# Order of the mixed steps changed, and the low part of a tile's x made by VectorE there

**Profile.** How to read it: one execution, slowest core, us unless ns; L and a number is a source line. 1 busy time by engine, 2 the same in 40 slices (tenths; PEclk the granted TensorE clock), 3 DMA queues, 4 the chain that set the end, 5 groups by cost and what they waited for, 6 DMA issues and landing times.

```text
span 847.2 us, 15414 instructions
## 1 busy us (share of the span) xinstructions
PE 819.4 (97%) x5704; PEld 687.9 (81%) x5704; DVE 601.2 (71%) x1457; ACT 466.2 (55%) x965; POOL 38.9 (5%) x47
## 2 busy tenths in 40 slices
PE   6888899999999999999999999999999999999998
PEld 3556677777777777877889999999999999999997
DVE  7988777777777775488565777688667678666654
ACT  7988466666656554464444454574444456444443
POOL 1000000000000000121000000000000000000000
PEclk9999899999999999999999999999999999999999
DMA  6352011111111000100214111013111113111002
GB/s 218 90 183 76 16 54 54 53 52 39 54 53 47 25 25 15 51 1 0 75 51 148 52 50 48 28 50 125 50 51 50 28 48 124 51 51 50 26 1 75
DMA packets 67034, 49.51 MB, mean 58 GB/s; under 512 B 9360, under 2 KB 57488, under 8 KB 66960
## 3 DMA queue, kind: packets, MB, share of 16 engines
q1 hardware_dynamic: 66960, 48.53, 19.2%
HBM read 43.79 MB, written 4.72 MB: 57 GB/s over the span
## 4 chain that ended last, share of the span: by engine, by line
PE 90%; DVE 5%; issue 2%; ACT 2%; DMA 0%; POOL 0%; SPq 0%; DVEq 0%; ACTq 0%
PE m_bk L1405 10%; PE tt_bk L1535 10%; PE tt_bk L1533 10%; PE tt_bk L1534 10%; PE s_bk L1429 7%; PE s_bk L1275 4%; PE tt_bk L1334 4%; PE o_bk L1342 4%; PE o_bk L1429 4%; PE s_bk L1585 3%; PE s_bk L1586 3%; PE s_bk L1584 3%; PE m_bk L1585 2%; PE m_bk L1586 2%; PE s_bk L1405 2%
## 5 line engine op out<-in xcount | busy, mean ns | idle before, releaser
L1535 PE MATMUL tt_bk<-xc_hi,wc_lo 128*128 128x384 f32 x476 | 160.1, 336 | 0.0
L1533 PE MATMUL tt_bk<-xc_hi,wc_hi 128*128 128x384 f32 x476 | 160.0, 336 | 0.0
L1534 PE MATMUL tt_bk<-xc_lo,wc_hi 128*128 128x384 f32 x476 | 159.9, 336 | 0.0
L588 ACT ACTIVATE p_nat<-p_nat,negmax 128x512 f32<-128x512 f32 (+2 forms) x144 | 83.0, 578 | 58.2 <-DVE negmax L900 58.1
L1120 DVE TENSOR_TENSOR wc_lo<-wc_raw,wc_hi 128x768 fp32r<-128x768 f32 x72 | 78.3, 1088 | 31.8 <-ACT wc_hi L653 31.8
L1533 PEld LDWEIGHTS tt_bk<-xc_hi,wc_hi 128*128 128x128 f32 x476 | 89.5, 188 | 6.1
L1534 PEld LDWEIGHTS tt_bk<-xc_lo,wc_hi 128*128 128x128 f32 x476 | 89.4, 188 | 6.1
L1535 PEld LDWEIGHTS tt_bk<-xc_hi,wc_lo 128*128 128x128 f32 x476 | 89.4, 188 | 0.0
L900 DVE CUSTOM_DVE_ANT_0 p_nat<-s_bk,mask 128x384 f32<-128x384 f32 (+2 forms) x124 | 54.9, 489 | 21.7 <-PE s_bk L1275 21.3
L653 ACT CAST wc_hi<-wc_raw 128x768 fp32r<-128x768 f32 x72 | 64.4, 945 | 3.1 <-DVE wc_raw L1114 3.1
L1334 PE MATMUL tt_bk<-ident,p_nat 128*128 128x128 f32 x400 | 56.6, 277 | 8.1 <-ACT pT L595 7.9
(11 more groups left out here) (215 smaller groups left out, 1786.8 us busy)
## 6 DMA issues: line engine op xcount, KB each, us to landing
wc_raw<-in_moe_w_val SPq DMA_DIRECT2D x36, 256.0 KB, 3.0
wc_raw<-in_moe_w_gate SPq DMA_DIRECT2D x36, 256.0 KB, 3.4
qkT<-in_q SPq DMA_DIRECT2D x16, 288.0 KB, 2.8
qkT<-in_k SPq DMA_DIRECT2D x16, 288.0 KB, 3.3
v_raw<-in_v SPq DMA_DIRECT2D x16, 256.0 KB, 2.7
out<-o_sb SPq DMA_DIRECT2D x15, 256.0 KB, 2.8
w_raw<-in_moe_w_out SPq DMA_DIRECT2D x12, 256.0 KB, 5.0
turned<-in_k SPq DMA_DIRECT2D x32, 72.0 KB
```

What stands on the lines that cost most here:

```text
L588: nc.scalar.activation(p_tile(g, tile), p_tile(g, tile), ACT.Exp, bias=negmax[:, n:n + 1], scale=-1.0, accum_out=den[:, n:n + 1]).then_inc ...
L1533: mm(o, hi[:, k, c, :], xc_hi[:, j, c, :], start=start and c == 0, stop=False, skip_group_check=True)
L1534: mm(o, hi[:, k, c, :], xc_lo[:, j, c, :], start=False, stop=False, skip_group_check=True)
L1535: last = mm(o, lo[:, k, c, :], xc_hi[:, j, c, :], start=False, stop=c == 1, skip_group_check=True)
```

**Starting point.**

- median time: 849.36 us
- the profiled execution: time, span: 849.21 us, 847.2 us
- TensorE busy: 819.4 us (97%)
- VectorE / ScalarE / GpSimd busy: 601.2 (71%) / 466.2 (55%) / 38.9 us (5%)
- chain that ended last: PE 90%, DVE 5%, issue 2%, ACT 2%
- TensorE busy, 110 to 150 us and 200 to 300 us: 40.00 of 40 us, 100.00 of 100 us
- TensorE, 90 to 100 us: busy 6.88 us, granted clock 0.66
- `moe_hidden(0)`: wait ahead of it, its start: 1.17 us, 72.08 us
- `x_lo`, GpSimd, 18 times: 1.265 to 1.924 us, median 1.548 us

**Reference program.**

```python
scores = where(causal, -1e9, q @ k.T / 8);  a = exp(scores - max);  a /= a.sum(-1) + 1e-9
q_p = phi(q);  mem = (q_p @ M_prev) / (q_p @ z_prev + 1e-6)
attn = g * mem + (1 - g) * (a @ v)            # g = sigmoid(beta)
h = x @ w_in;  solu = h * softmax(h)
x = (solu - mean) / sqrt(var + 1e-6) * g_ln @ w_out
out = (sigmoid(x @ w_gate) * (x @ w_val)) @ w_out2
```

**Patch.** In the mixed steps `x_lo` is made by VectorE: at the end of the step ahead, or, for tiles 0 and 4, in front of `scale_memory`. The first two maxima and exponentials of pair 6 move from the start of step t = 1 to the end of step t = 0. In t = 1 the third batch of normalization (`normalize(g-1, 2)`) moves behind the low part of the layer norm and two units of maxima. In the last mixed step (g = 16, t = 11) `weighted(14)` moves ahead of the two sets of transposes, and the copies of ScalarE and VectorE are reordered to match. The small tables made at the start need 6 fewer gate operations and 4 fewer copies (of wider shape). Tiles 13 to 17 keep GpSimd's `x_lo`.

```diff
--- before.py
+++ after.py
@@ -551,12 +551,9 @@
                 nc.gpsimd.tensor_tensor(st[:, 6:7], st[:, 5:6], half[:, :], ALU.pow).then_inc(rstd_ok, 1)
 
             def step(g):
-                if g >= M0:
-                    rstd(g - M0)
-                if g >= M0 - 1:
-                    split_x(g - M0 + 1)
-
-            for g in range(PAIRS + 1):
+                rstd(g - M0)
+
+            for g in range(M0, PAIRS + 1):
                 step(g)
 
             split_x(T_END + 2)
@@ -772,13 +769,13 @@
                     split_w2(f)
 
             def step(g, t):
-                if g < PAIRS:
+                if t != 1 and g < PAIRS:
                     exp_tile(g, 0)
                     exp_tile(g, 1)
-                if t > 1:
+                if t > 1 and g < PAIRS:
                     moe_ln(t - 1)
                 keep_both(g - 2)
-                if t == 1:
+                if t == 1 or g == PAIRS:
                     moe_ln(t - 1)
                 if t in OWN:
                     moe_x(t, x_done(t))
@@ -800,6 +797,9 @@
                 if t == 0:
                     keep_pt(g - 1, 6)
                 moe_square(t)
+                if t == 0:
+                    exp_tile(g + 1, 0)
+                    exp_tile(g + 1, 1)
                 if t:
                     keep_pt(g - 1, 6)
                 if t and g < PAIRS:
@@ -870,14 +870,16 @@
                 last = nc.vector.memset(p_nat[b][:, p_at[TAIL_TILE] + S:P_COLS], 0.0)
             last.then_inc(zeros, 1)
             dve.wait_ge(gates_e, 1)
-            for b in range(B):
-                nc.vector.tensor_scalar(inv_g[:, b * H:(b + 1) * H], gate_e[:, 0, :], 1.0, None, ALU.add)
-                last = nc.vector.tensor_scalar(inv_1g[:, b * H:(b + 1) * H], gate_e[:, 1, :], 1.0, None, ALU.add)
+            for to, k in ((inv_g, 0), (inv_1g, 1)):
+                last = nc.vector.tensor_scalar(to[:, :].rearrange("p (b h) -> p b h", b=B),
+                                               gate_e[:, k, :].unsqueeze(1).broadcast_to([P, B, H]), 1.0, None, ALU.add)
             last.then_inc(gates, 1)
             dve.wait_ge(gates, 1)
-            for n, (h, _) in enumerate(order):
-                if h < BOTH:
-                    nc.vector.tensor_copy(loc_tab[:, :, n], inv_1g[:, h:HEADS:2])
+            by_head = inv_1g[:, :].rearrange("p (q h) -> p q h", h=2)
+            for n in range(0, NB - 1, 2):
+                h = order[n][0]
+                of = by_head if h != order[n + 1][0] else by_head[:, :, h:h + 1].broadcast_to([P, PAIRS, 2])
+                nc.vector.tensor_copy(loc_tab[:, :, n:n + 2], of)
             for h in range(2):
                 r = slice(h * D, h * D + D)
                 last = nc.vector.tensor_copy(loc_tab[r, :, order.index(TAIL_TILE)], inv_1g[r, h:HEADS:2])
@@ -953,6 +955,11 @@
                 nc.vector.scalar_tensor_tensor(out=w2_lo[:, f:f + 1, :], in0=w2_stage(f), scalar=g_col[:, f:f + 1],
                                                in1=w2_hi[:, f:f + 1, :].bitcast(F32), op0=ALU.mult,
                                                op1=ALU.subtract).then_inc(w2_lo_ok, 1)
+
+            def split_x(t):
+                dve.wait_ge(x_hi_ok, t + 1)
+                nc.vector.tensor_tensor(x_lo[:, :, :], xT[:, :, bass.ds(t * P, P)],
+                                        x_hi[:, :, :].bitcast(F32), ALU.subtract).then_inc(x_lo_ok, 1)
 
             def moe_max(t, even=False):
                 dve.wait_ge(h_ready, t + 1)
@@ -1027,20 +1034,27 @@
                 normalize(g, 0)
 
             def step(g, t):
-                if g < PAIRS:
+                if t != 1 and g < PAIRS:
                     unit_max(g, 0)
                     unit_max(g, 1)
-                if t > 1:
+                if t > 1 and g < PAIRS:
                     moe_store_x(t - 2)
                 normalize(g - 1, 1)
-                if t > 1:
+                if t > 1 and g < PAIRS:
                     moe_ln_low(t - 1)
-                normalize(g - 1, 2)
-                if t == 1:
+                if t != 1:
+                    normalize(g - 1, 2)
+                if g == PAIRS:
+                    moe_store_x(t - 2)
+                if t == 1 or g == PAIRS:
                     moe_ln_low(t - 1)
                 if g < PAIRS:
                     unit_max(g, 2)
                     unit_max(g, 3)
+                if t in OWN:
+                    split_x(t)
+                if t == 1:
+                    normalize(g - 1, 2)
                 scale_memory(g - 1, 0)
                 scale_memory(g - 1, 1)
                 if g < PAIRS:
@@ -1063,12 +1077,17 @@
                     split_w2(W2_LO_TILE[g][1])
                 moe_rows(t)
                 moe_stats(t)
+                if t == 0:
+                    unit_max(g + 1, 0)
+                    unit_max(g + 1, 1)
                 if t == 1:
                     split_w2(W2_LO_TILE[g][2])
                 if t and g < PAIRS:
                     unit_max(g, 6)
                 moe_var(t)
                 moe_norm(t)
+                if t + 1 not in OWN:
+                    split_x(t + 1)
 
             dve.wait_ge(gates, 2)
             for g in range(M0):
@@ -1458,6 +1477,9 @@
             def step(g, t):
                 if g < PAIRS:
                     scores(g, 0)
+                if g == PAIRS:
+                    pe.wait_ge(u_ok, t)
+                    weighted(g - 2)
                 if t > 1:
                     moe_out_t(t - 2)
                 if t:
@@ -1467,7 +1489,8 @@
                     moe_transpose(t - 1)
                 elif t == 1:
                     pe.wait_ge(u_ok, t)
-                weighted(g - 2)
+                if g < PAIRS:
+                    weighted(g - 2)
                 if t == 1:
                     moe_transpose(t - 1)
                 wait(pe, yt_ok, t - 1)
```

**Outcome.** Change in run time: -0.35%.

The changed kernel takes 845.72 us (median of 10 runs, 845.13 to 846.04), the kernel before, run beside it, 848.98 us (10 runs, 846.68 to 849.87). The ratio is 0.9965, with a 95% interval of 0.9956 to 0.9973: 3.3 us less. The profiled execution took 845.13 us (before: 849.21), its span is 843.4 us (before: 847.2).

The account below looks back on a forecast made before the run. TensorE was taken to set the time in the mixed steps, with gains only from its few waits. Terms 2.3 + 1.3 + 0.5 + 0.3 - 0.6 - 0.6 = 3.2 us off 849.4 gave 846.2 us, within 843.8 to 848.4.

Parts of the forecast that it names:

- The saved wait: Start of t = 1, TensorE's waits for `u_moe` and `ln_lo`: memory product near 91.1 us instead of 93.39, 2.3 us saved.
- VectorE's wait for the high part of x: At t = 1, VectorE waits for `x_hi`, pushed back by early exponentials; in the bad case this eats the gain there.
- The clock term: Behind the t = 1 wait: a shorter wait may leave the clock full, returning 2.7 us; half counted, 1.3 us.
- Two losses: Tile 4's `x_lo` behind VectorE's maxima, 0.6 us or more; t = 11's memory product behind transposes, casts and `ln_lo`, net 0.6 us.
- One term: Start of the kernel, small tables made with fewer operations: may give 0.3 us.
- Tile 0's earlier low part: Tile 0's `x_lo`, made by VectorE, should land 0.5 us earlier.
- the sum of 3.2 us: Whole kernel: 2.3 + 1.3 + 0.5 + 0.3 - 0.6 - 0.6 = 3.2 us saved of 849.4.
- the 1.9 counted: All terms but the clock's 1.3 us: 2.3, 0.5 and 0.3 us gained, 0.6 and 0.6 us lost.
- the rival explanation for the whole gain: Experiments' rival: GpSimd beside VectorE was the main cost; `x_lo` on VectorE alone brings most of 3.3 us; no chance given.

**Why the prediction was right.**

The forecast was 846.2 us, between 843.8 and 848.4, and faster by over 0.2% with a chance of 0.74. Measured: 845.72 us against 848.98.

**The main cause is the order of work around one wait.** At the start of the second mixed step TensorE stood 0.89 us and then 3.12 us, waiting for the scaled rows and for the low part of the layer norm of tile 0, and its clock fell. After the change the two waits are 0.34 and 1.33 us and the clock stays full. The reordering of VectorE's and ScalarE's lists around this place alone, with every low part of x left on GpSimd, brings 4.4 us (844.09 us against 848.46). Making the low part of x on VectorE alone brings nothing in the medians (848.66 us).

**The saved wait was sized right.** The prediction put 2.3 us on it: the two early maxima fit into VectorE's idle time, the third normalization batch leaves the path. From the first products of tile 0 to those of tile 1 the distance fell by 2.89 us, of which 0.57 us is the memory product in between at full instead of low clock (1.38 to 0.81 us): 2.32 us. VectorE's wait for the high part of x, which the prediction feared here, was under 0.1 us.

**The clock term was 2.7 us, counted by half.** In the profile before, the granted clock was 0.66 from 90 to 100 us and the first 12 products of tile 1 took 5.08 us; after, 1.00 and 2.94 us. That is 2.14 us and, with the memory product, 2.71. All of it came back in the profiled pair. With VectorE held up on purpose in the changed kernel, a wait of 2.53 us left the clock full (2.98 us for the 12 products) and one of 3.72 us did not (4.54 us). The medians moved by 3.3 us and the profiled executions by 4.1. All but the clock made 1.4 us of that, so about 1.9 us of the 2.7 show in the medians, where 1.3 were counted. The reason seems to be that the kernel before doesn't always pay: 15 of its 71 executions took only 846.4 to 846.7 us, which is the profiled 849.21 us less the 2.7, and their mean clock was 0.998 where it is on record, the highest of all. That the clock stayed full behind the wait in these is likely and not shown, since none was profiled. Against them the change saves under 1 us. Counting the term by half was a hedge between the two outcomes, no forecast of either.

**Two losses were seen, and were larger than counted.** VectorE's low part of tile 4's x stands behind its maxima: 0.86 us of new wait, counted as 0.6; the maxima's end at 167.4 us and the 0.69 us that the subtraction takes, against GpSimd's end at 167.18 us, give 0.9. Given back to GpSimd for that tile alone, the kernel takes 844.45 us, 1.3 us less, of which the profile shows 0.9 us between the products of tile 2 and of tile 5. In the last mixed step the weighting of v came ahead of the transposes; the 0.68 us wait for the copy of y went, and 1.61 us behind the low part of the layer norm came: 0.94 us lost, counted as 0.6. With the old order the kernel takes 844.55 us.

**One term did not show.** 0.3 us were counted for fewer operations in the start tables. With the old tables the changed kernel takes 845.47 us against 845.72: with the new ones VectorE stands 0.64 us idle ahead of its first maximum, until TensorE's first scores come, which themselves wait 4.4 us for the load of k. Tile 0's earlier low part, counted as 0.5 us, gave 0.5 us (TensorE's wait ahead of it fell from 1.17 to 0.68 us).

So the sum of 3.2 us met the measured 3.3 us with errors that cancel, and that it came so close is luck. The clock gave more than the 1.3 us counted: about 0.6 us more in the medians, 1.4 us more in the profiled pair. Everything else gave 0.5 us less than the 1.9 counted: the two losses took 0.6 us more, the start gave 0.1 us instead of 0.3, and a term that was not counted brought 0.2 to 0.3 us, since the device time is 1.8 us over the profiled span instead of 2.0.

**GpSimd beside VectorE** was the rival explanation for the whole gain. It holds VectorE up: the scaling of 128x1024 took 1.80 us beside GpSimd's subtraction and 0.81 us without, four normalizations 2.17 and 1.14 us. The Trainium skill says in "GPSIMD Engine Reference", section "Specifications", that GpSimd's SBUF interfaces are shared with VectorE and contend with it for some forms of instruction; the trace agrees, with about 1 us for one subtraction of 1.3 us. But who begins first matters. In the kernel before the scaling was held up twice up to the end of the mixed steps: for tile 0, where GpSimd began 0.03 us ahead of it, and for tile 11 (1.58 us), where GpSimd began 0.26 us ahead; the latter cost TensorE nothing, tile 11 to 12 being 18.93 us before and after. In nine steps between, t = 11 among them, GpSimd began 0.4 us behind the scaling, and then the scaling kept its 0.81 us and GpSimd's subtraction took 1.54 to 1.56 (start us, us, kernel before):

```profile
86.27 1.28 POOL L546 TENSOR_TENSOR x_lo<-xT,x_hi 128x512 fp32r<-128x512 f32 x1 [0.38 <-ACT x_hi L616]
...
320.45 0.81 DVE L996 TENSOR_SCALAR u_moe<-u_moe,st 128x1024 f32<-128x1024 f32 x1
...
320.84 1.54 POOL L546 TENSOR_TENSOR x_lo<-xT,x_hi 128x512 fp32r<-128x512 f32 x1 [0.80 <-ACT x_hi L616]
```

As for its worth at tile 0, the same subtraction on VectorE takes 0.69 us of the same path, and from tile 5 to tile 10, with GpSimd or without, the kernel takes 115.83 us: VectorE has idle time there, and TensorE has none.

**What to carry to other kernels.**

- Where one engine is full, price a change at the few places where that engine waits, and follow each wait to the last thing that it waits for. Of the thirteen moved subtractions those of tiles 5 to 10 changed nothing; one gained half a microsecond and one cost 0.9 us, because of what stood ahead of it in VectorE's list.
- A wait on TensorE can cost more than its length. Here 1.8 us less of waiting for one semaphore brought 2.7 us more behind it through the clock, in the profiled pair. And such a cost need not come in every execution: look at all times of a kernel, and not only at its profile.
- An operation moved ahead in an in-order list pushes all behind it. Tile 4's subtraction between VectorE's maxima gained 0.7 us at its own wait, with a batch of normalization out of its way, and lost 0.4 us by the next tile; the layer norm's low part ahead of the second batch gained 0.4 us and lost 1.2 us at waits up to 9 us later. The best version (843.29 us) keeps the reordering around the long wait, leaves tile 4's low part on GpSimd, and in the last step only has TensorE transpose the layer norm's rows ahead of y.

**What the runs showed of the hardware.**

- TensorE's granted clock stayed full behind waits of 1.3, 1.5, 2.5 and 2.9 us at the start of the second mixed step (12 products in 2.94 to 2.99 us) and was low behind waits of 3.1, 3.6 and 3.7 us (5.08, 4.55 and 4.54 us), in one profile each. At the low level products of 128x512 began every 0.43 us, at full every 0.23 us. The Trainium skill, page "TensorE: Matmul & The Clock Gate", section "What's actually happening", has the two levels at 1.2 and 2.4 GHz; the trace agrees: 512 columns in 0.43 us are 1.2 GHz, and the 0.23 us at full are a little over the 0.21 us that its 2.4 GHz would give, an estimate from that figure.
- The cost of the low clock differed between profiles: 2.1 us on those products where a wait of 0.9 us had come shortly ahead of the long one, 1.6 us in the two kernels where the wait ahead was at most 0.32 us. Where the wait of 0.9 us had come, the clock was low already for the memory product at the end of the 3.1 us (1.38 us); behind 3.6 and 3.7 us that product still ran at full (0.81 us) and the clock was low only behind it. So the length of the one wait doesn't decide alone. Whether the earlier wait is the reason was not tried.
- GpSimd's subtraction of 128x512 took 1.26 to 1.30 us at its shortest and 1.55 us in most of the mixed steps; VectorE's took 0.69 us. VectorE's scaling was held up (1.80 and 1.58 us instead of 0.81) where GpSimd had begun 0.03 and 0.26 us ahead of it, and not where it had itself begun 0.39 us ahead; VectorE's maxima, which read the banks of TensorE's products, kept their 0.56 and 0.29 us beside GpSimd's subtraction in t = 4 of the kernel before.
